# Local attention of one batch and experts of the preceding batch in one block

**Profiler page.** One profiled execution on the slowest core, in us unless ns is written; L12 is line 12 of the kernel. 1 busy time (PEld: TensorE's weight loads), 2 busy tenths in 40 slices (PEclk: granted clock), 3 DMA queues, 4 the chain that ended last, 5 costly groups with the idle time before them and its releaser, 6 DMA issues. The chain is left out here.

```text
span 654.1 us, 16023 instructions
## 1 busy us (share of the span) xinstructions
PE 578.7 (88%) x6100; PEld 478.2 (73%) x6100; DVE 321.4 (49%) x807; ACT 276.8 (42%) x733; POOL 96.3 (15%) x189
## 2 busy tenths in 40 slices
PE   5718976896898899989989979799999999999998
PEld 3516654674685598779759749688989899898986
DVE  5424756575625435634653684754435344343412
ACT  3409756585645534533544453534133141322301
POOL 2006100010036412221232331300000000000000
PEclk9976989798999699989999998999999999999999
DMA  6697576766022100000000000400000000000000
GB/s 150 153 214 159 116 166 159 172 153 156 3 67 80 33 2 2 2 1 0 0 1 17 2 1 2 130 33 1 32 16 16 32 0 32 0 32 16 17 33 16
DMA packets 75409, 36.23 MB, mean 55 GB/s; under 512 B 68320, under 2 KB 68320, under 8 KB 75360
## 3 DMA queue, kind: packets, MB, share of 16 engines
q1 hardware_dynamic: 75360, 35.56, 22.0%
HBM read 21.77 MB, written 4.46 MB: 40 GB/s over the span
## 5 line engine op out<-in xcount | busy, mean ns | idle before, releaser
L44 PE MATMUL ps_H<-XH,w_kL 128*128 128x256 f32 (+1 forms) x288 | 81.5, 283 | 1.2 <-ACT square L1514 1.2
L1514 ACT ACTIVATE square<-ps_H 128x512 f32<-128x512 f32 (+1 forms) x36 | 20.5, 573 | 143.7 <-PE ps_H L46 141.6
L46 PE MATMUL ps_H<-XH,w_kH 128*128 128x256 f32 (+1 forms) x288 | 81.0, 281 | 0.0
L45 PE MATMUL ps_H<-XL,w_kH 128*128 128x256 f32 (+1 forms) x288 | 81.0, 281 | 0.0
L44 PEld LDWEIGHTS ps_H<-XH,w_kL 128*128 128x128 f32 x288 | 54.8, 190 | 2.1 <-ACT square L1514 1.4
L44 PE MATMUL ps_V<-w_vH,HL 128*128 128x512 f32 x136 | 53.8, 396 | 2.1 <-DVE HL L1566 2.1
L45 PEld LDWEIGHTS ps_H<-XL,w_kH 128*128 128x128 f32 x288 | 54.9, 190 | 0.4
L46 PEld LDWEIGHTS ps_H<-XH,w_kH 128*128 128x128 f32 x288 | 54.8, 190 | 0.0
L45 PE MATMUL ps_V<-w_vL,HH 128*128 128x512 f32 x136 | 53.7, 395 | 0.0
L46 PE MATMUL ps_V<-w_vH,HH 128*128 128x512 f32 x136 | 53.5, 394 | 0.0
L1582 DVE TENSOR_TENSOR square<-square 128x512 f32<-128x512 f32 (+1 forms) x36 | 24.4, 680 | 45.3 <-ACT square L1514 45.3
(11 more groups left out here) (238 smaller groups left out, 1435.9 us busy)
## 6 DMA issues: line engine op xcount, KB each, us to landing
out_dram<-gate SPq DMA_DIRECT2D x17, 256.0 KB, 2.0
QKn<-in_k_l_dram SPq DMA_DIRECT2D x32, 128.0 KB, 2.6
QKn<-in_q_l_dram SPq DMA_DIRECT2D x32, 128.0 KB, 2.8
VW<-in_v_l_dram SPq DMA_DIRECT2D x40, 96.0 KB, 2.1
VW<-VW SPq DMA_DIRECT2D x24, 130.0 KB, 3.7
VW<-VW SPq DMA_DIRECT2D x8, 325.0 KB, 3.6
VW<-VW SPq DMA_DIRECT2D x8, 260.0 KB, 3.9
raw_b<-in_moe_w_k_dram SPq DMA_DIRECT2D x8, 256.0 KB, 2.8
```

The source lines that it names most:

```text
L44: nc.tensor.matmul(out, al, bh, start=(starts and k == 0), stop=False)
L45: nc.tensor.matmul(out, ah, bl, start=False, stop=False)
L46: last = nc.tensor.matmul(out, ah, bh, start=False, stop=(ends and k == n - 1))
L1514: nc.scalar.activation(square[:, g % 2, 0:2 * n], ps_H[:, g % 2, 0:2 * n], ACT.Relu).then_inc(relued, 1)
```

**Old kernel.**

| quantity | before |
|---|---|
| time, median of 3 runs | 654.04 us (651.9 to 656.6) |
| span of the profiled execution | 654.1 us |
| TensorE busy (PE) | 578.7 us, 88% |
| VectorE busy (DVE) | 321.4 us, 49% |
| ScalarE busy (ACT) | 276.8 us, 42% |
| GpSimd busy (POOL) | 96.3 us, 15% |
| moved by DMA | 36.23 MB |
| first projection of the experts starts | 178.4 us |
| first load of the channel mix's w_v starts | 410.1 us |
| first product with w_v starts | 424.1 us |

**Reference program.**

```python
# local attention, per batch and head
s_g = scale * q_g @ cat(k_g, k_l).T;        out_g = softmax(s_g) @ cat(v_g, v_l)
s_l = scale * cat(q_l @ k_g.T, where(|i - j| <= 32, q_l @ k_l.T, -1e9))
out_l = softmax(s_l) @ cat(v_g, v_l)
x = cat(out_g, out_l)                       # (4, 544, 512), heads side by side
# experts, per batch
w = softmax over the two largest of x @ w_gate
for e in range(4):
    a = softmax(causal(scale * (x @ wq[e]) @ (x @ wk[e]).T))
    out += w[e] * (a @ (x @ wv[e]) @ wo[e])
# channel mix
xk = mu_k * x + (1 - mu_k) * x_prev;        xr = mu_r * x + (1 - mu_r) * x_prev
out = sigmoid(xr @ w_r) * (relu(xk @ w_k) ** 2 @ w_v)
```

**Patch.** Attention and experts now stand in one block. The order is written as steps t. Steps 0 to 15 hold attention alone: the 12 units of batch 0 and the first 4 of batch 1. Steps 16 to 51 each hold one unit of attention (until the 48 are done) and one of 12 slots of the experts of batch 0, 1 or 2. The experts of the last batch have a block of their own with 12 slots. The lags of attention are 1, 2 and 3 steps in place of 3, 4 and 6, and its exponentials stand behind the scores of the same step. Hardware loops are unrolled. Attention, experts and channel mix share five PSUM tiles (8 banks). The ring of queries and keys holds 3 pairs of heads in place of 4. Differences of neighbouring tokens are computed in the channel mix, chunk by chunk, and all of w_v is loaded during the experts of the last batch.

```diff
-        UH, UB = 6, 12
-        TURN, WEIGH, BACK = 3, 4, 6
+UNITS = 12
+MIXED = 9
+SLOTS = 12
+LAG_TURN, LAG_WEIGH, LAG_BACK = 1, 2, 3
+FIRST_SLOT = UNITS + 4
+STEPS = FIRST_SLOT + SLOTS * (B - 1)
+RING = 3
...
@@ attention block before, TensorE @@
-                def step(b, i):
-                    turn_at(b, i, G_AT, turn_global)
-                    stage(b, i, TURN, turn_probs)
-                    turn_at(b, i, K_AT, turn_keys)
-                    turn_at(b, i, Q_AT, turn_queries)
-                    stage(b, i, BACK, turn_back)
-                    if i < UB:
-                        scores_ready(b, i)
-                    stage(b, i, WEIGH, weigh)
-                    if i < UB:
-                        scores(b, i)
...
@@ shared block, TensorE @@
+                for t in range(STEPS):
+                    at.turn_probs(t)
+                    if not shared(t):
+                        at.turn(t)
+                        at.turn_back(t)
+                        at.weigh(t)
+                        at.scores(t)
+                        continue
+                    b, s = slot_of(t)
+                    ex.scores(b, s)
+                    at.weigh(t)
+                    ex.first(b, s)
+                    at.turn(t)
+                    ex.weigh(b, s)
+                    at.scores(t)
+                    at.turn_back(t)
+                    ex.second(b, s)
+                    ex.turn_probs(b, s, t)
...
@@ shared block, ScalarE @@
+                for t in range(STEPS):
+                    at.keep_probs(t)
+                    at.split_hi(t)
+                    if not shared(t):
+                        at.keep_turned(t)
+                        at.keep_out(t)
+                        at.exps(t)
...
+                    else:
+                        b, s = slot_of(t)
+                        ex.exps(b, s)
+                        ex.keep_first(b, s)
+                        at.keep_turned(t)
+                        ex.y_high(b, s)
+                        at.keep_out(t)
+                        at.exps(t)
+                        ex.keep_second(b, s)
+                        ex.keep_probs(b, s)
+                    at.split_weights(t)
...
@@ shared block, VectorE, shared steps @@
+                    b, s = slot_of(t)
+                    ex.gate_ranks(b, s)
+                    ex.maxima(b, s)
+                    at.norm(t)
+                    ex.gate_shares(b, s)
+                    ex.keep_keys(b, s, 0)
+                    at.keep_keys(t)
+                    ex.y_low(b, s)
+                    at.maxima(t)
+                    ex.invert(b, s)
+                    ex.keep_keys(b, s, 1)
+                    at.split_lo(t)
+                    ex.keep_probs(b, s)
...
+    def first(b, s):
+        if s in (0, 1, 3, 4):
+            project(b, s % 3, s // 3, 0)
+        elif s == 2:
+            values(b, 0)
+            values(b, 1)
+        elif 5 <= s < 9 and b:
+            output(b, 2 * (s - 5))
+
+    def second(b, s):
+        if s in (0, 1, 3, 4):
+            project(b, s % 3, s // 3, 1)
+        elif s == 2:
+            for t in range(2, 5):
+                values(b, t)
+        elif 5 <= s < 9 and b:
+            output(b, 2 * (s - 5) + 1)
...
+    nc.vector.tensor_tensor(keep.step[:, :, 0:n], xP[:, :, at + 1:at + 1 + n], xP[:, :, at:at + n], ALU.subtract).then_inc(keep.stepped, 1)
...
+                for f in range(8):
+                    sp.dma_start(keep.raw_v[:, f, :], w_v[P * f:P * f + P, :]).then_inc(keep.v_raw_loaded[f], 16)
```

More of the change, by code:

```diff
@@ new lines, in scored_before, with results_before, scored_to, results_to @@
+def scored_before(n):
+    return 10 * (n // UNITS) + 5 * (n % UNITS // 6) + min(n % 6, 5)
+def results_before(n):
+    return 10 * (n // UNITS) + 5 * (n % UNITS // 6) + min(n % 6, 4)
+def scored_to(n):
+    return scored_before(min(n, LAST_UNIT) + 1)
+def results_to(n):
+    n = min(n, LAST_UNIT)
+    return results_before(n) + (0 if n % 6 == 4 else 1)
+def place(n):
+    u = n % UNITS
+    return (4 * (u // 6) + u % 6) % 4
+def shared(t):
+    return t >= FIRST_SLOT
+def turning(t, table):
+    if t == -1:
+        return 0
+    b, i = divmod(t, UNITS)
+    if i not in table:
+        return None
+    per = 2 if table is G_AT else 4
+    n = per * b + table[i]
+    return n if n < per * B else None
@@ new lines, in attention_scalar, with keep_turned, exps, keep_probs @@
+def attention_scalar(nc, act, keep, a, e, banks):
+    def keep_turned(t):
+        g, q = turning(t, G_AT), turning(t, Q_AT)
+        bank = banks.t_bank(t)
+        if g is not None:
+            b, hf = divmod(g, 2)
+            act.wait_ge(a.g_turned, g + 1)
+            if b:
+                act.wait_ge(a.scored, 10 * b - 10 + 5 * hf + 5)
+                act.wait_ge(a.kg_kept, 4 * b - 4 + 2 * hf + 2)
+            for r in range(2):
+                rows = slice(64 * r, 64 * r + 64)
+                nc.scalar.activation(a.GQ[rows, hf, :, r, :], bank[rows, 0:2 * SG].rearrange("p (a s) -> p a s", a=2),
+                                     ACT.Copy, scale=SCALE)
+            nc.scalar.activation(a.GT[:, hf, :, :], bank[:, 2 * SG:4 * SG].rearrange("p (a s) -> p a s", a=2),
+                                 ACT.Copy).then_inc(a.g_kept, 1)
+        if q is not None:
+            b, pair = divmod(q, 4)
+            act.wait_ge(a.q_turned, q + 1)
+            before = 10 * b + 5 * (pair // 2 - 1) + 2 * (pair % 2) + 2
+            if before > 0:
+                act.wait_ge(a.scored, before)
+            nc.scalar.activation(a.QT[:, pair % 2, :], bank[:, :], ACT.Copy, scale=SCALE).then_inc(a.q_kept, 1)
+    def exps(t):
+        n = t
+        if n > LAST_UNIT or n % 6 == 5:
+            return
+        act.wait_ge(a.maxed, scored_to(n))
+        if n % 6 == 4:
+            for pr in (a.probs_g[:, 0:5, SG:P], a.probs_g[:, 0:6, :].rearrange("p c k -> p (c k)")
+                       .rearrange("p (a k) -> p a k", k=SG)[:, 0:24:23, :]):
+                last = nc.scalar.activation(pr, pr, ACT.Exp, bias=a.nmax_g[:, 2:3])
+            last.then_inc(a.exped, 1)
+            return
+        for r in range(2):
+            for k in range(2):
+                pr, at = a.probs[:, place(n), r, k, :], 2 * r + k
+                last = nc.scalar.activation(pr, pr, ACT.Exp, bias=a.nmax[:, place(n), at:at + 1])
+        last.then_inc(a.exped, 1)
+    def keep_probs(t):
+        n = t - LAG_TURN
+        if not 0 <= n <= LAST_UNIT:
+            return
+        act.wait_ge(a.turned, n + 1)
+        if n >= 2:
+            act.wait_ge(a.weighed, n - 1)
+        k = 4 if n % 6 < 5 else 2
+        nc.scalar.activation(a.PTs[:, n % 2, 0:k, :].rearrange("p j q -> p (j q)"), banks.p_bank(n)[:, 0:P * k],
+                             ACT.Copy).then_inc(a.pt_kept, 1)
+    def keep_out(t):
+        n = t - LAG_BACK
+        if not 0 <= n <= LAST_UNIT or n % 6 == 4:
+            return
+        b, hf, v, pair, half = parts(n)
+        bank = banks.x_bank(n)
+        act.wait_ge(a.x_turned, results_before(n) + 1)
+        at = 1 + S * b
+        if v == 5:
+            for r in range(2):
+                rows = slice(64 * r, 64 * r + 64)
+                last = nc.scalar.activation(keep.xP[rows, 2 * hf:2 * hf + 2, at:at + SG],
+                                            bank[rows, 0:P].rearrange("p (a r s) -> p a r s", a=2, r=2)[:, :, r, :], ACT.Copy)
+            last.then_inc(a.x_kept, 1)
+            return
+        at += SG + 256 * half
+        nc.scalar.activation(keep.xP[:, pair, at:at + 256], bank[:, 0:256], ACT.Copy).then_inc(a.x_kept, 1)
+    def split_hi(t):
+        for dc in x_split_at(t):
+            b = (t - 10) // UNITS
+            act.wait_ge(a.x_kept, 10 * b + (5 if dc < 2 else 10))
+            if b:
+                act.wait_ge(e.qk_done, 8 * b)
+            nc.scalar.activation(keep.XH[:, dc, 0:S], keep.xP[:, dc, 1 + S * b:1 + S * b + S], ACT.Copy).then_inc(keep.x_hi, 1)
+    def split_weights(t):
+        for n in split_at(t):
+            if n == 0:
+                act.wait_ge(a.raw_loaded, 16 * RAW_LOADS)
+            nc.scalar.activation(keep.pieces[n][1], keep.pieces[n][0], ACT.Copy).then_inc(a.split_step, 1)
+    steps = Kept()
+    steps.keep_turned, steps.exps, steps.keep_probs, steps.keep_out = keep_turned, exps, keep_probs, keep_out
+    steps.split_hi, steps.split_weights = split_hi, split_weights
+    return steps
@@ new lines, in experts_pool, with set_up, scale @@
+def experts_pool(nc, pool, keep, e):
+    def set_up():
+        for k in range(2):
+            nc.gpsimd.tensor_copy(e.ident2[:, k, :], keep.identb[0:SG, 0:SG])
+        nc.gpsimd.memset(e.causal[:], 0.0).then_inc(e.pool_step, 1)
+        nc.gpsimd.memset(e.lower[:], 1.0).then_inc(e.pool_step, 1)
+        pool.wait_ge(e.pool_step, 2)
+        nc.gpsimd.affine_select(out=e.causal[:], in_=e.causal[:], compare_op=ALU.is_ge, fill=NEG, base=0,
+                                pattern=[[-1, P]], channel_multiplier=1).then_inc(e.pool_step, 1)
```

(133 more changed lines are left out.)

2100 lines of the change are left out of this document (976 added, 1124 removed).

**Forecast.** TensorE was taken as the fullest engine but not full, with an exposed chain in steps alone; 95 us, 270 us and 54 us made 419 against 410 us, less about 2 us in the channel mix: 661 us, range 638 to 690 us.

**After the run.** Change in run time: +8.4%.

| | before | after |
|---|---|---|
| time, median | 652.97 us (649.75 to 656.6, 4 runs) | 707.8 us (704.38 to 708.98, 4 runs) |
| span of the profiled execution | 654.1 us | 705.4 us |
| mean granted clock of TensorE | 0.955 | 0.92 |
| shared work starts (before: global scores of the unit that is number 16 after) | 75.75 us | 106.9 us |
| first projection of the last batch | 338.57 us | 381.21 us |

The ratio is 1.0842, with a 95% interval of 1.0803 to 1.0881: the changed kernel is slower by 8.4%, where 661 us, 1.2% slower, was forecast as the likeliest. The time lies outside the stated range of 638 to 690 us.

What follows compares the result with a forecast made beforehand.

Steps and rivals of the forecast that it cites:

- The mechanism: Whole kernel: expert work fills attention's gaps in shared steps, while the shorter lag exposes a chain of waits in steps alone.
- Start-up and 16 steps of attention alone: Before shared work: 13 us to first scores, 16 times 2.7 us of work, 13 times 3.0 us of waiting, 95 us.
- The chain: Steps alone: scores, mask, exponentials, then the probabilities' transpose directly behind in TensorE's queue; about 3.0 us waiting per scored unit.
- the upper end of the range: Whole kernel, 690 us: the lower granted clock (0.83 in 0 to 60 us) spread over the half idle steps alone.
- 36 shared steps: Attention with three expert batches: 2.7 + 4.2 = 6.9 us of work, 7.5 us a step with waits, 270 us.
- The strongest way to the other side: Shared steps: other queues never hold TensorE, so 36 steps at 6.9 us are 22 us less, 639 us.
- The last batch and what follows it: Experts of the last batch alone: 54 us, closing the sum that was compared with 410 us before.
- The sum of 419 us: Start-up and steps alone 95 us, shared steps 270 us, last batch 54 us; set against 410 us now.
- the mark at 410 us: Time in the kernel before against which the forecast set its 419 us, with the channel mix following.
- 2 us saved in the channel mix by weights loaded earlier: Channel mix, after the 419 us: weights loaded earlier save about 2 us, giving 661 us.
- Transfers hide behind the steps alone: Steps alone: the transfers of 0 to 60 us mostly hide behind their work and waiting, 95 us.

**Why the prediction was wrong.**

The mechanism was named and its direction was right; the size was not. The changed kernel took 707.8 us against 653.0, 8.4% more, and 661 us had been forecast. The steps that failed are three terms of the sum: the last batch and the work behind it (28 us too few, 17.5 of them left out of the comparison), the work of the steps alone, which was priced at the old clock (about 10 us too few), and the shared steps, whose two parts were each 14 us wrong and cancelled. The main cause of the loss is the order of TensorE's instructions: attention's probabilities are turned (transposed) at the start of a step, right behind the scores of the same unit at the end of the step before, so the chain of mask, maxima and exponentials, 2.9 us, closes nearly every step alone (14 waits, 41 us in all) and holds TensorE in 21 of the 36 shared steps (21 us in all). With the turn moved behind the next scores in the steps alone the kernel took 678.3 us; with it moved behind the experts' scores in the shared steps 676.9 us; with both and the first mixing spread over several slots 641.4 us, which is 1.7% less than the kernel before.

Point by point, against the trace (a span of 705.4 us, 44 more than forecast):

- **Start-up and 16 steps of attention alone, put at 95 us: 106.9 us, 12 more.** The chain was sized well (13 waits of 3.0 us; in the trace 41 us in 14 waits). The work was not: 2.7 us for each step had been taken from a stretch in which TensorE was busy seven tenths of the time, at a granted clock of 0.90, and it became 3.3 us (52.7 us in 16 steps) at a granted clock of 0.76. The failing step is that the lower clock was put into the upper end of the range instead of into the likeliest case. With small products that nobody reads in the gaps, the clock was 0.98 and shared work started 15 us earlier.
- **36 shared steps, put at 270 us: 270.0 us.** The number was right by luck; its parts were not. 6.9 us of work a step had been assumed, with a unit of attention in each of 36 steps. But 16 of the 48 units are done in the steps alone, so 32 are left, and the four units too many are 11 us: with 32 the same sum gives 6.6 us a step, and the trace has 6.5, at a clock of 0.91 (234.4 us of work in 36 steps in place of 248). Against that, 0.6 us of waiting had been assumed and 1.0 us was idle, over half of it for the exponentials (35.6 us in all in place of 22). With the turn late, at a clock of 0.98, the work is 6.0 us a step (215.5 us in 36).
- **The strongest way to the other side: no queue holds TensorE in shared steps, which would save 22 us there and give 639 us.** Removing only the waits for attention's exponentials brought 31 us: idle time fell by 11.2 us, and the work by 18.9 at the higher clock, which the sum had left out.
- **The last batch and what follows it, 54 us and then as before: 28 us too few.** This is the largest error, and most of it is bookkeeping. The sum of 419 us ended with the last batch's 54 us, and was set against the mark at 410 us, which in the kernel before stands 71.5 us behind that batch's first projection (338.6 us): its output projections and the first products of the channel mix lie between. 17.5 us had been left out on one side. Another 10.3 us are real (95.8 us against 85.5 up to the first product with w_v). 2.3 of them lie before the second projection of queries, where TensorE works for the first 5.2 us at the lower clock (0.50). The other 8 lie behind it. There VectorE has a lump of 4.3 us of mixing ahead of the next maxima; with it spread over slots this stretch was 4.4 us shorter and the kernel took 5.5 us less. What the remaining 3.5 us are is not shown.
- **The change of blocks: 4.3 us** in which TensorE stood idle between the shared block and the last batch's; not in the forecast.
- **2 us saved in the channel mix by weights loaded earlier:** the stretch behind the first product with w_v is 1.6 us shorter. The first split of w_v still comes at 466.0 us, 11 us ahead of the first product; loading it early did not let it be split earlier, since the splits stand in the next block's code.
- **Transfers hide behind the steps alone:** right for the changed kernel, where TensorE waited for the exponentials and hardly for a load. With the chain gone they come back: TensorE waits 6.5 us for the copies of V at 22 us, and a later split of the experts' weights won nothing, since TensorE then stood 10 us until the next copies of V had landed.

What mixing the two layers brings shows in the corrected order: the 32 units and three expert batches that took 262.8 us in series take 239.9 us in shared steps. The early stretch gives no gain (78 us against 76), the change of blocks costs 4.3 us, and the last batch takes about 4 more than before.

Open are the remaining 3.5 us in the last batch, how much of the gain in the shared steps the clock alone would bring, and why stretches with the same instructions differ by up to 7 us from run to run (267.7 to 274.7 us for the shared steps and the change of blocks).

**What to carry to other kernels.**

When stages are staggered by a lag of one step, count what stands on the in-order engine between a stage and the one that needs its result through other engines: here nothing did in a step alone, and moving one instruction group behind its neighbours was worth 30 us twice, with the same lag by name. An exposed chain on TensorE costs its own length and also the clock of the work around it, so price it at both. Filling the gaps with products that nobody reads pays where they fit into the wait: in the steps alone 27.5 us of them took the place of 26.7 us of waiting, and the kernel gained 20 us; in the shared steps 33.9 us of them took the place of 17.2 us, and it gained 5. Moving the chain out of the way gained 29.5 and 30.9. And when a sum is compared with a mark in the old trace, let both end at the same instruction; and count the units that are left, not the steps that could hold one.

**What the runs showed of the hardware.**

- With gaps of 2.9 us between bursts of about 3 us TensorE's granted clock was 0.76 on average in the 16 steps of attention alone; with 32 small bfloat16 products (2.1 us) behind the scores of 13 of them it was 0.98, and the whole kernel took 20 us less despite the added work.
- With waits of at most 1.4 us in front of the turn, 21.3 us in all in 36 shared steps, the clock was 0.91; with the turn moved, which left 0.4 us of them, it was 0.98; with small products in their place 0.99.
- Projections (128x272) that follow the change of blocks, 4.3 us idle, took 0.43 us each for the first 5 us, at a granted clock of 0.50, and 0.29 us later. With small products up to 1.2 us before them they took 0.29 us from the start.
